# The first two expert slots are filled from the early tokens of one expert, and slot 0 takes its token numbers from a sum made on the chip

## The edit

The expert with the most tokens among the early tiles (the lead) is put at place 0, and the other experts move behind it. Slots 0 and 1 are taken from its early tokens alone, so that they depend on the early ranks only. For slot 0 the token numbers are not read from the table: VectorE compares the rank of each early token with the 128 places of the slot, multiplies by the token number and sums over the 16 tiles (three operations on 128 x 16 x 128 elements at most), and one TensorE product with a column of ones sums over the partitions. GpSimd gathers slot 0 after 9 of the 16 early table writes, and slot 1 after all 16 have landed. The products that count the late tiles stand inside slot 0, the DVE work on the late ranks behind the first copy of slot 0, and the table of the slots (which expert, which rows) behind the copies of slot 0. The weights of the lead wait for its number, those of the expert at place 1 for the last product with w_out instead of for the transpose of slot 0. The ranking products of the early tiles are moved ahead of the last two quarters of the hidden product of tile 17, and two of the GpSimd products of tile 17 stand behind the first two table writes. The diff, without declarations:

```diff
@@ -286,6 +301,9 @@
                 base = half * HALF_W
                 sp.dma_start(WALL[:, base:base + KD * FE].rearrange("p (k f) -> p k f", k=KD), w1_v[e]).then_inc(s["experts_loaded"], 16)
                 sp.dma_start(WALL[:, base + KD * FE:base + HALF_W].rearrange("p (f n) -> p f n", f=FEB), w2_v[e]).then_inc(s["experts_loaded"], 16)
+
+            def expert_at(place):
+                return sp.value_load(order_i[0:1, bass.ds(place, 1)], min_val=0, max_val=E - 1)
 
             for st in range(LOOP):
                 for b in range(1, B):
@@ -303,20 +321,21 @@
                         store_rows(2 * m + 1)
 
             sp.wait_ge(s["late_filled"], len(LATE_BANK))
-            load_expert(0, 0)
+            sp.wait_ge(s["lead_ready"], 1)
+            load_expert(expert_at(0), 0)
             for t in LAST:
                 store_rows(t)
             sp.wait_ge(s["experts_loaded"], 32)
-            sp.wait_ge(s["xgT_filled"], 1)
-            load_expert(1, 1)
+            sp.wait_ge(s["dense_filled"], y_fill(NT - 1))
+            load_expert(expert_at(1), 1)
             sp.wait_ge(s["table_ready"], 1)
             with sp.Fori(0, E // 2 - 1) as i:
                 for half in range(2):
-                    e = i * 2 + (2 + half)
+                    place = i * 2 + (2 + half)
                     last = sp.value_load(end_i[0:1, bass.ds(i * 2 + half, 1)], min_val=1, max_val=SLOTS)
                     sp.wait_ge(s["slot_done"], last)
-                    sp.wait_ge(s["experts_loaded"], e * 32)
-                    load_expert(e, half)
+                    sp.wait_ge(s["experts_loaded"], place * 32)
+                    load_expert(expert_at(place), half)
             for i in range(2):
                 sp.wait_ge(out_stored[i], 16 * ((SLOTS + 1 - i) // 2))
 
...
@@ -344,11 +363,14 @@
                                      base=0, pattern=[[1, P]], channel_multiplier=-1))
             exact = dict(allow_small_or_imprecise_dtypes=True)
             const(pool.iota(desc[:], [[-1, E]], base=E, channel_multiplier=0, **exact))
+            const(pool.iota(places[:], [[1, E]], base=0, channel_multiplier=0, **exact))
             const(pool.iota(thr[:], [[P, NT]], base=0, channel_multiplier=0, **exact))
             const(pool.iota(slot_i[:], [[1, SLOTS + 2]], base=0, channel_multiplier=0, **exact))
             const(pool.iota(slot_row[:], [[P, SLOTS + 2]], base=0, channel_multiplier=0, **exact))
             const(pool.iota(base[:], [[CAP, E]], base=0, channel_multiplier=0, **exact))
             const(pool.iota(pair[:, :, 0], [[P, NT]], base=0, channel_multiplier=1))
+            const(pool.iota(token[:], [[P, EARLY]], base=-NOBODY, channel_multiplier=1, **exact))
+            const(pool.iota(place_r[:], [[1, P]], base=0, channel_multiplier=0, **exact))
             const(pool.memset(table_init[:, :, 1], 0))
             const(pool.iota(table_init[:, :, 0], [[0, ROWS // P]], base=NOBODY, channel_multiplier=0))
             pool.wait_ge(s["const_ready"], n_const[0])
@@ -400,20 +422,62 @@
                 for piece in range(4):
                     gate(st, piece)
 
-            for t in LAST:
-                for f in range(0, NF, 4):
-                    pool.wait_ge(s["cos_done"], FULL * 8 + (t - LAST[0]) * 4 + f // 8 * 2 + 2)
-                    hs = HS[:, f:f + 4, t % 2 * P:t % 2 * P + P]
-                    nc.gpsimd.tensor_tensor(hs, hs, R16[:, f:f + 4, :], ALU.mult).then_inc(s["gated_done"], 1)
-
             def write_table(t):
                 pool.indirect_dma_start(
                     out=table, out_offset=bass.IndirectOffsetOnAxis(ap=dest_i[:, t:t + 1], axis=0),
                     in_=pair[:, t, :], in_offset=None).then_inc(s["table_written"], 16)
+            def late_product(t, quarter):
+                f = 4 * quarter
+                pool.wait_ge(s["cos_done"], FULL * 8 + (t - LAST[0]) * 4 + f // 8 * 2 + 2)
+                hs = HS[:, f:f + 4, t % 2 * P:t % 2 * P + P]
+                nc.gpsimd.tensor_tensor(hs, hs, R16[:, f:f + 4, :], ALU.mult).then_inc(s["gated_done"], 1)
+
+            for quarter in range(4):
+                late_product(LAST[0], quarter)
+            late_product(LAST[1], 0)
+            late_product(LAST[1], 1)
             pool.wait_ge(s["rows_ready"], 1)
             pool.wait_ge(s["table_written"], 16)
-            for t in range(EARLY):
+            for t in range(2):
                 write_table(t)
+            late_product(LAST[1], 2)
+            late_product(LAST[1], 3)
+            for t in range(2, 9):
+                write_table(t)
+            pool.wait_ge(s["lead_ids_ready"], 1)
+            for i in range(2):
+                pool.wait_ge(y_stored[i], 16 * (EARLY // 2))
+            pool.indirect_dma_start(
+                out=XG[:, 0, :], out_offset=None, in_=y_dram[0:EARLY * P, :],
+                in_offset=bass.IndirectOffsetOnAxis(ap=lead_ids[:, 0:1], axis=0),
+                bounds_check=EARLY * P - 1, oob_is_err=False).then_inc(gathered[0], 16)
+            for t in range(9, EARLY):
+                write_table(t)
+
+            def load_ids(sl, a, rows=addr_i):
+                row = pool.value_load(rows[0:1, bass.ds(sl, 1)], min_val=0, max_val=ROWS - P)
+                pool.dma_start(TB[:, a, :], table[bass.ds(row, P), :]).then_inc(ids_loaded[a], 16)
+
+            def gather(sl, a, turn, tokens=N):
+                pool.wait_ge(ids_loaded[a], turn * 16 + 16)
+                wait(pool, s["xgT_filled"], sl - 3, carry)
+                pool.indirect_dma_start(
+                    out=XG[:, a, :], out_offset=None, in_=y_dram[0:tokens, :],
+                    in_offset=bass.IndirectOffsetOnAxis(ap=TB[:, a, 0:1], axis=0),
+                    bounds_check=tokens - 1, oob_is_err=False).then_inc(gathered[a], 16)
+
+            def scatter(sl, a, a2):
+                wait(pool, s["y_scaled"], sl + 1, carry)
+                pool.indirect_dma_start(
+                    out=out, out_offset=bass.IndirectOffsetOnAxis(ap=TB[:, a, 0:1], axis=0),
+                    in_=YO[:, a2, :], in_offset=None,
+                    bounds_check=N - 1, oob_is_err=False).then_inc(out_stored[a2], 16)
+            pool.wait_ge(s["lead_ready"], 1)
+            pool.wait_ge(s["ids_cleared"], 1)
+            pool.wait_ge(s["table_written"], 16 * (EARLY + 1))
+            load_ids(1, 1, lead_addr)
+            load_ids(0, 0, lead_addr)
+            gather(1, 1, 0, EARLY * P)
             pool.wait_ge(s["rows_ready"], 2)
             for t in LAST:
                 write_table(t)
@@ -421,31 +485,7 @@
             pool.wait_ge(s["table_written"], 16 * (NT + 1))
             for i in range(2):
                 pool.wait_ge(y_stored[i], 16 * (NT // 2))
-
-            def load_ids(sl, a):
-                row = pool.value_load(addr_i[0:1, bass.ds(sl, 1)], min_val=0, max_val=ROWS - P)
-                pool.dma_start(TB[:, a, :], table[bass.ds(row, P), :]).then_inc(ids_loaded[a], 16)
-
-            def gather(sl, a, turn):
-                pool.wait_ge(ids_loaded[a], turn * 16 + 16)
-                wait(pool, s["xgT_filled"], sl - 3, carry)
-                pool.indirect_dma_start(
-                    out=XG[:, a, :], out_offset=None, in_=y_dram,
-                    in_offset=bass.IndirectOffsetOnAxis(ap=TB[:, a, 0:1], axis=0),
-                    bounds_check=N - 1, oob_is_err=False).then_inc(gathered[a], 16)
-
-            def scatter(sl, a, a2):
-                wait(pool, s["y_scaled"], sl + 1, carry)
-                pool.indirect_dma_start(
-                    out=out, out_offset=bass.IndirectOffsetOnAxis(ap=TB[:, a, 0:1], axis=0),
-                    in_=YO[:, a2, :], in_offset=None,
-                    bounds_check=N - 1, oob_is_err=False).then_inc(out_stored[a2], 16)
-            pool.wait_ge(s["ids_cleared"], 1)
-            load_ids(0, 0)
-            load_ids(1, 1)
             load_ids(2, 2)
-            gather(0, 0, 0)
-            gather(1, 1, 0)
 
             def four_slots(i, first):
                 for j in range(4):
@@ -756,8 +796,7 @@
             dve.wait_ge(s["small_emptied"], SMALL["g", EARLY - 1] + 1)
             choose(early)
             late_reduce(17, 0)
-            late_reduce(17, 1)
-            weigh(early, 1)
+
             dve.wait_ge(s["tri_done"], 1)
             cp = SPB[:, 0, 0:EARLY * E].rearrange("p (t e) -> p t e", t=EARLY)
             rank = SPB[:, 0, EARLY * E:2 * EARLY * E].rearrange("p (t e) -> p t e", t=EARLY)
@@ -770,44 +809,79 @@
                 link(V.tensor_copy(dst[:, :sh, :], src[:, :sh, :]))
                 src, k2, sh = dst, 1 - k2, sh * 2
             counted = src[:, EARLY - 1, :]
+            late_reduce(17, 1)
+
+            link(V.tensor_reduce(lead[:, 0:1], counted, AX.X, ALU.max))
+            link(V.scalar_tensor_tensor(out=lead_is[:], in0=counted, scalar=lead[:, 0:1], in1=desc[:], op0=ALU.is_equal, op1=ALU.mult))
+            link(V.tensor_reduce(lead[:, 1:2], lead_is[:], AX.X, ALU.max))
```

(161 more changed lines are left out.)

## The program it belongs to

```python
def _attn_ref(q, k, v):
    scores = scale * np.matmul(q, k.transpose(0, 1, 3, 2))
    kth = np.partition(scores, -top_k, axis=-1)[..., -top_k:-top_k + 1]
    scores = np.where(scores >= kth, scores, -1000000000.0)
    ...                                    # softmax over the kept scores
    return np.matmul(attn, v)

def _moe_ref(x, w_in, w_out):
    h = x @ w_in                           # 2304 x 2048
    return (h * np.cos(h)) @ w_out         # 2304 x 512

def _moe2_ref(x, w_gate, w_output_gate, w1, w2):   # 8 experts, 512 -> 1024 -> 512
    logits = x @ w_gate
    e_idx = np.argmax(logits, axis=1)
    ...                                    # gate_w: softmax probability of the chosen expert
    eom = 1.0 / (1.0 + np.exp(-(x @ w_output_gate)))
    for e in range(E):
        mask = e_idx == e
        h = np.maximum(x[mask] @ w1[e], 0.0)
        out[mask] = gate_w[mask, None] * eom[mask, e, None] * (h @ w2[e])
    return out
```

## Baseline

| what | value |
|---|---|
| time, median of 3 runs | 1310.02 us (1308.95 to 1310.45) |
| profiled execution, its own time | 1311.28 us |
| its span in the profile | 1308.9 us |
| TensorE busy in the span | 1211.9 us (93%) |
| TensorE busy, 890 to 900 us | 8.13 us, granted clock 1.00 |
| TensorE busy, 900 to 910 us | 1.38 us, granted clock 0.56 |
| TensorE busy, 910 to 920 us | 2.09 us, granted clock 0.50 |
| TensorE busy, 920 to 1000 us | 80.00 us, granted clock 0.97 |

### Its profile

One profiled execution on the slowest core, in us unless ns is written; L12 is line 12 of the kernel. 1 busy time (PEld: TensorE's weight loads), 2 busy tenths in 40 slices (PEclk: granted clock), 3 DMA queues, 4 the chain that ended last, 5 costly groups with the idle time before them and its releaser, 6 DMA issues. The chain is left out here.

```text
span 1308.9 us, 17489 instructions
## 1 busy us (share of the span) xinstructions
PE 1211.9 (93%) x5746; PEld 776.0 (59%) x5747; DVE 843.3 (64%) x1690; ACT 620.6 (47%) x1032; POOL 556.2 (42%) x622
## 2 busy tenths in 40 slices
PE   2658999999999999999999998994999999999996
PEld 1436758758668578587686585772444444444443
DVE  7999998898999999989989997062111111111110
ACT  3455775776776857757757767240011111111110
POOL 2444664664654846646636557036111111111120
PEclk9977999999999999999999999997899999999998
DMA  9000011000011000010100000030441534340000
GB/s 354 13 9 17 10 49 40 26 9 17 19 38 49 19 25 18 9 37 21 57 17 10 17 1 1 17 135 19 157 154 36 182 135 156 136 163 32 23 6 0
DMA packets 31625, 73.02 MB, mean 56 GB/s; under 512 B 5658, under 2 KB 5658, under 8 KB 31040
## 3 DMA queue, kind: packets, MB, share of 16 engines
q1 hardware_dynamic: 25984, 62.43, 13.5%
q0 software_dynamic: 5568, 9.65, 2.3%
HBM read 64.55 MB, written 11.45 MB: 58 GB/s over the span
## 5 line engine op out<-in xcount | busy, mean ns | idle before, releaser
L667 DVE MAX8 tops<-scores_left 128x8 f32<-128x576 f32 x432 | 304.3, 745 | 0.0
L367 POOL TENSOR_TENSOR probs<-scores,probs 128x576 f32<-128x576 f32 x144 | 217.0, 1530 | 65.4 <-ACT probs L478 64.9
L921 PE MATMUL dense_banks<-weights,h_T 128*128 128x512 f32 x512 | 234.8, 602 | 10.4 <-POOL h_T L387 10.4
L910 PE MATMUL dense_banks<-x_T,weights 128*128 128x256 f32 x1024 | 234.9, 382 | 0.0
L669 DVE MATCH_REPLACE8 scores_left<-tops,scores_left 128x576 f32<-128x576 f32 x288 | 211.4, 740 | 0.0
L910 PEld LDWEIGHTS dense_banks<-x_T,weights 128*128 128x128 f32 x1024 | 190.1, 190 | 34.8 <-issue 11.1
L1038 PE MATMUL score_banks<-weights,x_gathered_T 128*128 x400 | 183.0, 601 | 1.0 <-DVE x_gathered_T L815 1.0
L1057 PE MATMUL dense_banks<-weights,expert_h_T 128*128 x400 | 183.8, 592 | 0.0
L921 PEld LDWEIGHTS dense_banks<-weights,h_T 128*128 128x128 f32 x512 | 93.0, 191 | 114.4 <-issue 95.1
L820 DVE COPY expert_h_T<-dense_banks 128x512 f32<-128x512 f32 x25 | 17.3, 692 | 186.3 <-PE dense_banks L1048 186.3
L667 DVE MAX8 tops<-scores 128x8 f32<-128x576 f32 x144 | 101.4, 745 | 46.0 <-ACT scores L492 45.9
(11 more groups left out here) (149 smaller groups left out, 1439.2 us busy)
## 6 DMA issues: line engine op xcount, KB each, us to landing
weights<-in_moe_w SPq DMA_DIRECT2D x16, 2048.0 KB, 10.9
k_T<-in_k_T SPq DMA_DIRECT2D x16, 320.0 KB, 3.2
v_rows<-in_v_blocks SPq DMA_DIRECT2D x16, 320.0 KB, 3.4
y_rows<-y_rows_sb SPq DMA_DIRECT2D x18, 256.0 KB, 2.0
q_T<-in_q_tiles SPq DMA_DIRECT2D x16, 256.0 KB, 3.0
weights<-in_moe_w_in SPq DMA_DIRECT2D x1, 4096.0 KB, 17.2
weights<-in_moe_w_out SPq DMA_DIRECT2D x1, 4096.0 KB, 24.6
q_T_blocks<-in_q_mixed SPq DMA_DIRECT2D x2, 512.0 KB, 3.9
```

The costliest lines, as they stand in the source:

```text
L367: nc.gpsimd.tensor_tensor(ex, SS[:, u % 3, i, :], ex, ALU.subtract).then_inc(s["masked_done"], 1)
L667: V.max(top, src).then_inc(s["tops_done"], 1)
L910: last = MM(HO[:, f % 2, 0:BT], win[:, kd, f * P:(f + 1) * P], XT[:, m % 2, kd, :], start=kd == 0, stop=kd == KD - 1)
L921: last = MM(HO[:, t, :], HS[:, f, t * P:(t + 1) * P], wout[:, f, :], start=f == 0, stop=f == NF - 1)
```

## Expected

TensorE was taken to bound the kernel: 18 us from the hole plus 3.1 us of clock, less 1.4 for late counts and 2 for slots 1 and 2, net 17.7 us, giving 1292.3 us, range 1289.5 to 1298.

## Measured

New time over old: 0.9919, so faster.

The changed kernel took 1299.83 us (1299.18 to 1300.77, 4 executions) against 1310.22 us before: a ratio of 0.9919, 95% interval 0.9907 to 0.9931. It is 10.4 us faster; 17.7 us were forecast, and 1299.83 lies outside the range of 1289.5 to 1298.

What follows compares the result with a forecast made beforehand.

Steps and rivals of the forecast that it cites:

- The hole and where it ends: TensorE between the last gate product and first expert product: the latter moves from 918.99 to 901 us, gaining 18 us.
- Slot 2, forecast at its limit: Slot 2's rows wait for the slot table near 923 us and come at about 929 to 930, just in time.
- The weight load beside the last table writes: The 4 MB load beginning at 896 us may delay slot 1's gather, due about 914; slots 1 and 2 together: 2 us.
- its way to end slower: Small transfers queue behind the weight load, slots 1 and 2 each wait about 12 us, clock halved twice: 1316 us; slower 0.03.
- The gather of slot 0 in 3.40 us: Slot 0's gather, issued at about 893 us, lands in 3.40 us, at 897, before the gate product ends.
- GpSimd's nine writes at 1.27 us each: Nine table writes from about 878.7 us, with two dense products of about 1.25 us, put slot 0's gather at about 893.
- "At full clock" behind a short wait: First expert products of slot 0 run at full clock: twelve take 5.31 instead of 8.40 us, gaining 3.1 us.
- The late counts inside slot 0 at 1.4 us: Counting the late tiles moves inside slot 0 on TensorE and pays back 1.4 us of the gain.
- its allowance of 2 us: Deduction of 2 us together for possible delays of the rows of slots 1 and 2, both at the limit.

## Looking back

### Why the prediction was wrong: right hole, but three prices were taken from an empty queue, a free DMA and a warm clock

The forecast was 1310.0 - 17.7 = 1292.3 us; the kernel took 1299.8 us, 10.4 us less than before. The main cause of the gain is as forecast: TensorE no longer stands idle for 15.39 us until the late tiles are ranked, written and read back. The main cause of the missing 7 us is that the two slots that were moved forward now need small transfers at the moment when other transfers are in flight, and TensorE's clock falls in the short waits that follow: with the 4 MB weight load held back the kernel took 1296.2 us, and with the clock kept up as well 1293.5 us.

- **The hole and where it ends: right.** The first expert product was forecast at 901 us and started at 902.97, against 918.99 before. All of the gain lies ahead of slot 1: from the end of the last gate product to slot 1's first product it took 38.34 us before and 27.89 after, 10.45 us less. Slot 2, forecast at its limit, waited for nothing.
- **The weight load beside the last table writes: seen, but sized at a share of 2 us.** This term failed by the most. The forecast had the rows of slot 1 there at about 914 us, just when they are wanted, and gave 2 us for them and those of slot 2 together; its way to end slower, 1316 us, gave each of the two 12 us. The rows came at 922.0. The changed kernel issues 4 MB of weights at 897.35 us; the DMA engines are full until 914, and the last early write takes 10.59 us to land. With the load held back until slot 2 it took 3.9 us, and 3.52 us in another run without a load at that time. TensorE waits 3.33 us before slot 1, and the ten transposes and products behind that wait take 4.41 us (922.07 to 926.48) instead of 3.0. With only this load held back, the wait is gone, the stretch from the last gate product to slot 1's first product falls from 27.89 to 22.68 us and the time to 1296.2 us. The Trainium skill, "DMA: Bandwidth & Descriptors", section "Issuing engines are not separate DMA queues", says that transfers issued from different engines share the same 16 DMA engines. The runs agree: a load issued by SyncE stretched GpSimd's last write from 3.9 to 10.6 us, and, when it began at 904 us instead, the id read of slot 1 from 2.0 to 5.68 us (1303.5 us in all).
- **The gather of slot 0 in 3.40 us: a step that failed.** That price was read where nothing stood in front of the gather. Here nine table writes are issued back to back ahead of it in the same queue, and it took 6.3 us in the changed kernel and 5.9 us with the load held back. Holding back the row store of tile 17 left it at 6.08 us, leaving out the writes behind it at 5.83; letting the nine writes ahead land first brought it to 3.44 us, in one execution. The extra time is 2.4 to 2.9 us. With 3.44 us the rows of slot 0, whose gather was issued at 894.61, would have been there at 898.05, before the last gate product ended at 898.59; instead TensorE waited 2.39 us for them.
- **GpSimd's nine writes at 1.27 us each: two were slower.** The first two took 3.09 and 1.89 us to issue, while VectorE ran its compare and its multiplication of 2.29 us each over 128 x 2048 elements (877.55 to 882.17); the later ones took 0.95 to 1.01. The full DMA engines are not the reason: the writes at 885.72 and 887.03 took 1.01 and 0.96 us with the DMA share still at 0.90. Although the first write began at 877.73, 1 us ahead of the forecast, the gather was issued at 894.61 instead of about 893. The Trainium skill, "SBUF — State Buffer", section "SBUF: two separate sides", says that GpSimd cannot write DMA descriptors while VectorE runs an operation in a mode that takes the port pair that the two share. No row shows whether these two operations hold it; the trace agrees only in that the writes were slow while they ran, and no run here moved the two apart, so for this kernel it is argued and not shown.
- **"At full clock" behind a short wait: wrong.** The forecast took 3.1 us for the clock that would not be lost. It put the loss down to the hole of 15.39 us, but in the kernel before the clock had fallen at about 901.1 us already, ahead of that hole and behind idle times of 0.68 and 1.30 us. In the changed kernel it is lost at the same place: behind idle times of 0.67 and 2.39 us, as the transposes of slot 0 began, the granted clock fell to 0.50 of full, 1.2 GHz, and the first eight expert products (records of the profile, two for each f32 product of the source) took 6.05 us. Two spare products in that wait, in the kernel with the load held back, kept the clock at 1.00; the eight products took 3.67 instead of 6.65 us, the stretch 19.69 instead of 22.68 us, and the time was 1293.5 instead of 1296.2 us.
- **The late counts inside slot 0 at 1.4 us: near enough.** They took 1.0 us (908.86 to 909.89).

Together: with the load held back and the clock kept up, the stretch is 38.34 - 19.69 = 18.65 us shorter than before, where the forecast had 18 + 3.1 - 1.4 = 19.7 us before its allowance of 2 us. The load (5.2 us) and the cold clock (3.0 us) are 8.2 of the 9.25 us between 19.7 and the 10.45 of the changed kernel. Not settled: whether, with the load where the change puts it, an earlier or faster slot 0 would be worth its time or would only lengthen slot 1's wait. The run that was to show it, with five spare products in the wait before slot 0, took 1300.9 us and held TensorE up by about 2 us itself.

### What to carry to other kernels

When work is pulled forward, price each small transfer with what is in flight beside it and ahead of it in its queue at the new time, not with the price that it had in the quiet stretch it leaves. A large prefetch that has slack should wait until the last small transfer on the critical path has landed: one changed wait gave 3.6 us here. It had slack: held back until slot 2, the load began at 936.64 us, and TensorE waited for nothing from slot 1 to the end. Held back only to 904 us, it met the last write and the id read, and cost 3.7 us more than in the changed kernel. And a hole that is cut to 2 us can still cost the clock: it did here, where idle times of 0.68 and 1.30 us had been enough in the kernel before.

### What the runs showed of the hardware that was not expected

- The last of a row of small indirect writes into DRAM (8 bytes on each of 128 partitions) took 3.5 to 3.9 us to land with no bulk load beside it and 10.6 us beside a 4 MB load; a 1 KB read took 2.0 us and 5.7 us.
- An indirect gather of 128 rows of 2 KB took 3.4 us with no write ahead of it in its queue, and 5.7 to 6.3 us behind a row of indirect writes of 8 bytes per partition. Beside a 4 MB load one took 7.6 us (issued at 934.63 us in the kernel with two spare products), and nothing waited for it.
- With the load held back, TensorE's clock fell from 2.4 to 1.2 GHz at about 903.0 us, behind idle times of 0.68 and 1.93 us with the last gate product (1.07 us) between them and four transposes (0.66 us) behind them; in the kernel before, behind 0.68 and 1.30 us. With the second one filled by two spare products, and idle times of 0.67 and 0.88 us left, it stayed at 2.4 GHz.
